# A seam between two batches' work is reordered, and the last chunk's tiles are taken singly, in a spectral mixer with two feed-forward layers

**Profile.** One profiled execution on the slowest core, in us unless ns is written; L12 is line 12 of the kernel. 1 busy time (PEld: TensorE's weight loads), 2 busy tenths in 40 slices (PEclk: granted clock), 3 DMA queues, 4 the chain that ended last, 5 costly groups with the idle time before them and its releaser, 6 DMA issues.

```text
span 1401.1 us, 22188 instructions
## 1 busy us (share of the span) xinstructions
PE 1356.1 (97%) x8652; PEld 1210.4 (86%) x8652; DVE 827.2 (59%) x1499; ACT 528.0 (38%) x957; POOL 349.6 (25%) x280
## 2 busy tenths in 40 slices
PE   7898899999999999999999999999999999999998
PEld 7667789898888899989888888988888989989887
DVE  4955687863445678864444568774445555555443
ACT  3373434433444344433444344444422232222221
POOL 2432246522222254432212154532200000000000
PEclk9999899999999999999999999999999999999999
DMA  7955537636445565554346475455333223231200
GB/s 181 225 159 174 159 108 183 158 84 169 118 134 151 142 157 138 145 125 133 105 131 189 111 186 137 124 130 153 88 102 91 66 55 91 61 72 42 61 16 23
DMA packets 291972, 170.88 MB, mean 122 GB/s; under 512 B 202640, under 2 KB 260500, under 8 KB 291628
## 3 DMA queue, kind: packets, MB, share of 16 engines
q1 hardware_dynamic: 271036, 140.55, 39.1%
q10 hardware_dynamic: 20832, 28.91, 6.6%
HBM read 100.59 MB, written 68.81 MB: 121 GB/s over the span
## 4 chain that ended last, share of the span: by engine, by line
PE 86%; DVE 9%; issue 2%; DMA 1%; ACT 1%; SPq 0%; POOL 0%; DVEq 0%; ACTq 0%; POOLq 0%
PE all_bank L104 16%; PE all_bank L105 15%; PE all_bank L106 15%; PE all_bank L1276 12%; PE all_bank L1278 12%; PE all_bank L1277 12%; DVE all_bank L983 1%; PE all_bank L1118 1%; PE all_bank L1189 1%; PE all_bank L1188 1%; DVE all_chunks L1007 1%; PE all_bank L1292 1%; DMA all_in<-in_x 1%; DVE all_turned_lo L994 1%; DVE pre_cross L889 1%
## 5 line engine op out<-in xcount | busy, mean ns | idle before, releaser
L1276 PE MATMUL all_bank<-all_w_parts,all_hidden_hi 128*128 128x256 f32 x1568 | 441.2, 281 | 0.0
L1278 PE MATMUL all_bank<-all_w_parts,all_hidden_hi 128*128 128x256 f32 x1568 | 440.3, 281 | 0.0
L1277 PE MATMUL all_bank<-all_w_parts,all_hidden_lo 128*128 128x256 f32 x1568 | 440.3, 281 | 0.0
L1000 DVE SCALAR_TENSOR_TENSOR all_hidden_lo<-all_bank,all_hidden_hi 128x512 fp32r<-128x512 f32 (+1 forms) x400 | 269.5, 680 | 279.4 <-ACT all_hidden_hi L762 278.7
L762 ACT ACTIVATE all_hidden_hi<-all_bank 128x512 fp32r<-128x512 f32 (+1 forms) x400 | 235.7, 589 | 430.6 <-PE all_bank L106 427.9
L104 PE MATMUL all_bank<-all_turned_lo,all_w_parts 128*128 128x512 f32 (+1 forms) x800 | 315.2, 394 | 8.1 <-DVE all_turned_lo L994 6.6
L105 PE MATMUL all_bank<-all_turned_hi,all_w_parts 128*128 128x512 f32 (+1 forms) x800 | 314.0, 392 | 0.0
L106 PE MATMUL all_bank<-all_turned_hi,all_w_parts 128*128 128x512 f32 (+1 forms) x800 | 313.6, 392 | 0.0
L1276 PEld LDWEIGHTS all_bank<-all_w_parts,all_hidden_hi 128*128 128x128 f32 x1568 | 295.3, 188 | 3.2 <-issue 1.0
L1277 PEld LDWEIGHTS all_bank<-all_w_parts,all_hidden_lo 128*128 128x128 f32 x1568 | 295.5, 188 | 2.0
L1278 PEld LDWEIGHTS all_bank<-all_w_parts,all_hidden_hi 128*128 128x128 f32 x1568 | 295.3, 188 | 0.0
(11 more groups left out here) (118 smaller groups left out, 1412.7 us busy)
## 6 DMA issues: line engine op xcount, KB each, us to landing
all_chunks<-tokens_scr SPq DMA_DIRECT2D x24, 512.0 KB, 4.3
out_y<-all_chunks SPq DMA_DIRECT2D x24, 512.0 KB, 3.1
x_scr<-all_xn SPq DMA_DIRECT2D x23, 512.0 KB, 2.9
all_blocks<-x_scr SPq DMA_DIRECT2D x184, 64.0 KB, 2.6
u_scr<-all_chunks SPq DMA_DIRECT2D x22, 512.0 KB, 3.4
all_blocks<-u_scr SPq DMA_DIRECT2D x176, 64.0 KB, 2.6
all_in<-a_scr SPq DMA_DIRECT2D x42, 224.0 KB, 3.9
c_scr<-all_out ACTq DMA_DIRECT2D x42, 224.0 KB, 2.6
```

The costliest lines, as they stand in the source:

```text
L1000: dve.scalar_tensor_tensor(hidden_lo[:, m, 0:w], ring[e % 4][:, 0:w], 0.0, hidden_hi[:, m, 0:w].bitcast(F32), ALU.max, ALU.subtract).then_ ...
L1276: pe.matmul(to, hidden_hi[:, m, token], lo, start=m == 0, stop=False)
L1277: pe.matmul(to, hidden_lo[:, m, token], hi, start=False, stop=False)
L1278: done = pe.matmul(to, hidden_hi[:, m, token], hi, start=False, stop=m == M - 1)
```

**Old kernel.**

- median of 3 runs: 1402.72 us (1400.5 to 1402.83)
- profiled execution: its own time, span: 1402.96 us, 1401.1 us
- busy: TensorE, VectorE, ScalarE, GpSimd: 97%, 59%, 38%, 25% of the span
- chain that ended last: PE 86%, VectorE 9%, issue 2%
- TensorE idle, longest kinds: 7.7 us for GpSimd's `part_lo` (2 times), 7.7 us for `direct` in batch 0 (13 times), 6.6 us for VectorE's `turned_lo` (7 times)
- an add of two tiles' sums (L1007), 147 times: 687 ns each

**Task.**

```python
def reference(x, filt_r, filt_i, U, V, w1_a, w2_a, gain, w1_b, w2_b):   # x: (4, 3136, 256) float32
    y = irfft(rfft(x, axis=1) * (filt_r + 1j * filt_i), n=3136, axis=1)
    h = y.transpose(0, 2, 1) @ U @ V                      # rank 32, along the sequence
    u = y + h.transpose(0, 2, 1)
    t = u + relu(u @ w1_a) @ w2_a                         # 256 -> 1024 -> 256
    xn = (t - mean(t)) / sqrt(var(t) + 1e-6) * gain       # over the last axis
    return t + relu(xn @ w1_b) @ w2_b
```

**Patch.** Columns 6 to 13 of batch 1 stand at places 0, 1, 3, 4, 5, 6, 7, 8 (before: 0, 1, 3, 4, 6, 7, 9, 10); the later stages keep their places. In round 0, chunk 1's turned operand is rounded, transposed and split at the third tile's place in place of the fourth's, and on VectorE ahead of that place's split of a late matrix piece. SyncE puts the loads of the first two columns ahead of chunk 1's tokens and the late matrix, and waits for chunk 0's tokens in between. The last chunk's normalised operand is turned ahead of the last tile of the chunk before; its two tiles' sums go to different banks, each is added and stored when it is done, and the second tile's two stores go out on two queues.

```diff
 EARLY = 6
+LATE_COLUMNS, FREQUENCIES_OF_1 = (0, 1, 3, 4, 5, 6, 7, 8), 20.5
...
     columns, frequencies_at, rows, done = {}, {}, {}, {}
     for b in range(1, B):
-        c0, gaps = (-1.5 * EARLY, (1.5, 2.5, 1.4)) if b == 1 else (PLACES * PER_BATCH * (b - 1) - 10, (1.4, 3.0, 1.4))
-        f0 = c0 + gaps[0] * (PAIRS - 1) + (10 if b == 1 else 6)
+        c0, gaps = 0 if b == 1 else PLACES * PER_BATCH * (b - 1) - 10, (1.4, 2.5 if b == 1 else 3.0, 1.4)
+        f0 = FREQUENCIES_OF_1 if b == 1 else c0 + gaps[0] * (PAIRS - 1) + 6
         r0 = f0 + gaps[1] * (PAIRS - 1) + 10
-        for i, (c, f, r) in enumerate(zip(spread(c0, gaps[0]), spread(f0, gaps[1]), spread(r0, gaps[2]))):
+        at = [*range(-EARLY, 0), *LATE_COLUMNS] if b == 1 else spread(c0, gaps[0])
+        for i, (c, f, r) in enumerate(zip(at, spread(f0, gaps[1]), spread(r0, gaps[2]))):
             if b > 1 or i >= EARLY:
                 columns[c] = b, i
...
         filled, hi_done, lo_done = mem.sem("filled"), mem.sem("hi_done"), mem.sem("lo_done")
         pair_summed, pair_taken = mem.sem("pair_summed"), mem.sem("pair_taken")
+        last_summed, last_taken = mem.sem("last_summed"), mem.sem("last_taken")
         tokens_loaded, tokens_stored = mem.sems("tokens_loaded", 4), mem.sems("tokens_stored", 4)
         stats_ready, stats_seen, moments_ready, var_ready, dev_ready = (mem.sem(n) for n in (
...
             def store_tokens(c):
                 s = c % 4
+                if c == CHUNKS - 1:
+                    sp.wait_ge(last_taken, 1)
+                    for low in range(2):
+                        sp.dma_start(out[low, FULL:N, :], tokens[s][low * REST:(low + 1) * REST, 0, :]).then_inc(tokens_stored[s], 16)
+                    sp.wait_ge(pair_taken, SUM["b", c, 0] + 1)
+                    sp.dma_start(out[2, FULL:N, :], tokens[s][0:REST, 1, :]).then_inc(tokens_stored[s], 16)
+                    return
                 sp.wait_ge(pair_taken, SUM["b", c, tiles(c) // 2 - 1] + 1)
-                if c == CHUNKS - 1:
-                    for low in range(2):
-                        rows = out[:, FULL:N, :].rearrange("(j l) p d -> l p j d", l=2)[low]
-                        sp.dma_start(rows, tokens[s][low * REST:(low + 1) * REST, 0:2, :]).then_inc(tokens_stored[s], 16)
-                    return
                 b, k = divmod(c, PER_BATCH)
                 rows = out[b, k * CHUNK:(k + 1) * CHUNK, :].rearrange("(p i) d -> p i d", i=NT)
...
             load_tokens(0)
             sp.wait_ge(matrix_split, 8)
+            transform(-4)
+            transform(-3)
+            sp.wait_ge(tokens_loaded[0], 16)
             load_tokens(1)
             load_late(0)
-            for g in range(-4, 0):
-                transform(g)
+            transform(-2)
+            transform(-1)
             for t in range(CHUNKS + 1):
                 for p in range(PLACES):
...
             for s in range(4):
                 last = [c for c in range(CHUNKS) if c % 4 == s]
-                sp.wait_ge(tokens_stored[s], 16 * (len(last) + (last[-1] == CHUNKS - 1)))
+                sp.wait_ge(tokens_stored[s], 16 * (len(last) + 3 * (last[-1] == CHUNKS - 1)))
         @block.scalar
...
                     transform(g + p)
                 for i in range(4):
-                    if t and i == 2:
+                    if 0 < t < CHUNKS and i == 2:
                         round_turned("x", t - 1)
-                    if t == 0 and i == 3:
+                    if t == 0 and i == 2:
                         round_turned("u", 1)
                     sums_out(g + 4 + i)
...
                     if 1 < t + 1 < CHUNKS and i == turned_at(t + 1):
                         round_turned("u", t + 1)
+                    if t == CHUNKS - 1 and i == 3:
+                        round_turned("x", t)
                     if t < CHUNKS and i == 1:
                         act.wait_ge(var_ready, t + 1)
                     sums_out(g + 12 + i)
                     transform(g + 12 + i)
+            c = CHUNKS - 1
+            act.wait_ge(pair_taken, SUM["b", c, 0] + 1)
+            act.dma_start(out[3, FULL:N, :], tokens[c % 4][REST:2 * REST, 1, :]).then_inc(tokens_stored[c % 4], 16)
         @block.gpsimd
...
                 dve.tensor_tensor(pair, sums(n), pair, ALU.add).then_inc(pair_taken, 1)
+            def take_last(i):
+                c = CHUNKS - 1
+                n, tile = SUM["b", c, 0], tokens[c % 4][:, i, :]
+                if i == 0:
+                    dve.wait_ge(last_summed, 1)
+                    dve.tensor_tensor(tile, sums(n)[:, 0, :], tile, ALU.add).then_inc(last_taken, 1)
+                else:
+                    dve.wait_ge(pair_summed, n + 1)
+                    dve.tensor_tensor(tile, sums(n + 1)[:, 1, :], tile, ALU.add).then_inc(pair_taken, 1)
             def mix(c):
                 dve.wait_ge(tokens_loaded[c % 4], 16 * (c // 4 + 1 + (c == CHUNKS - 1)))
...
                     transform(g + p)
                 for i in range(4):
-                    if t and i == 2:
+                    if 0 < t < CHUNKS and i == 2:
                         rest_of_turned("x", t - 1)
                     if t < CHUNKS and i % 2 and i < tiles(t):
                         take_first(t, i // 2)
+                    if t == 0 and i == 2:
+                        rest_of_turned("u", 1)
                     if t == 0:
                         split_late(0, 4 + i)
-                    if t == 0 and i == 3:
-                        rest_of_turned("u", 1)
                     if t == 1:
                         split_late(1, 2 * i)
...
                     if t < CHUNKS and i == 0:
                         variance(t)
-                    if t and i % 2 and i < tiles(t - 1):
+                    if t == CHUNKS - 1 and i == 3:
+                        rest_of_turned("x", t)
+                    if t == CHUNKS and i < 2:
+                        take_last(i)
+                    elif t and i % 2 and i < tiles(t - 1):
                         take("b", t - 1, i // 2)
                     if t < CHUNKS and i == 2:
...
                 token = slice(i * 128, (i + 1) * 128)
                 to = sums(n)[:, i % 2, :]
+                if x == "b" and c == CHUNKS - 1 and i == 1:
+                    pe.wait_ge(pair_taken, n)
+                    to = sums(n + 1)[:, 1, :]
                 for m in range(M):
                     if i == 0:
...
                 if i % 2:
                     done.then_inc(pair_summed, 1)
+                elif x == "b" and c == CHUNKS - 1:
+                    done.then_inc(last_summed, 1)
             def mix(c):
...
                         mix(t + 1)
                     transform(g + p)
-                if t and not by_memory("x", t - 1):
+                if t and t < CHUNKS and not by_memory("x", t - 1):
                     pe.wait_ge(xn_ready, NT * (t - 1) + tiles(t - 1))
                     turn("x", t - 1, xn)
...
                     pe.wait_ge(late_split, 2 * M)
                 for i in range(4):
+                    if t == CHUNKS - 1 and i == 3:
+                        pe.wait_ge(xn_ready, NT * t + tiles(t))
+                        turn("x", t, xn)
                     if t and i < tiles(t - 1):
                         second("b", t - 1, i)
```

**Forecast.** TensorE, busy in 97% of the span, bounds the kernel; its idle or slow stretches give 6.68 + 3.2 + 1.01 + 1.05 + 0.3 + 0.7 = 12.9 us, so 1402.7 - 12.9 = 1389.8 us, range 1387.5 to 1395.5.

**Effect.** Change in run time: -0.66%.

The changed kernel took 1392.68 us (median of 4 runs, 1391.3 to 1393.53), the kernel before 1401.93 us in the same comparison: a ratio of 0.9934, with a 95% interval of 0.9917 to 0.9951. That is 9.25 us less; the interval stands for 6.9 to 11.6 us. The forecast was 1389.8 us in a range of 1387.5 to 1395.5.

A forecast was written before the change was run, and what follows sets the result against it.

The forecast's parts named there:

- The main cause: Between chunks 0 and 1: TensorE's 6.68 us wait before a batch 1 column product comes from program order and goes.
- The columns' places: Between chunks 0 and 1: column products move up between the tiles' sums, each two places behind a finished rounding; no separate size.
- The prediction's count: At the moved column products of batch 1: the last one's input is split before TensorE comes to it.
- The clock's share: Behind the 6.68 us stall: half of 3.00 + 3.40 us at half the granted clock, 3.2 us, comes back.
- The seam's term: Between chunks 0 and 1: the 6.68 us stall and 3.2 us of half clock behind it are won.
- The forecast's rival: VectorE's late-matrix splits or loads come too late, stall and half clock move into chunk 1: about 1403 us; within 0.2%, 0.03.
- the 1.01 us for the first column's earlier input: Before the first column: putting the input loads first should remove TensorE's 1.01 us wait.
- The end's term: At the kernel's end: 1.05 us wait for the last chunk's operand, 0.3 shorter add, about 0.7 shorter store issue are won.

**Why the prediction was right, and where its sum was too large.**

**The main cause is one of program order at the seam, as forecast.** TensorE stood 6.68 us for a column product of batch 1 because ScalarE's program put that column's rounding behind the rounding of chunk 1's turned operand, and VectorE turned that operand only after the second pair of chunk 0's sums, although it had idled 3.33 us ahead of them. The change lets VectorE turn it in that gap. With this turn alone the kernel took 1395.50 us, a ratio of 0.9963 to the kernel before, 5.2 us; with the columns' new places alone 1398.46 us (0.9985, 2.1 us); with the new end alone 1398.18 us (0.9982, 2.5 us); with the new load order alone 1401.26 us (0.9998, nothing that can be measured). With all but the loads it took 1390.49 us (0.9930), with all of it 1392.68 us (0.9934). The turn is the largest part: the stretch between chunk 0's first column and chunk 1's second products got 8.2 us shorter with the whole change, 5.7 us with the turn alone and 2.2 us with the columns alone.

**The columns' places were judged rightly as help and not as cause.** Moved alone, they leave a stall of 4.36 us: the last column then waits for a bank that ScalarE empties behind the same rounding. With the turn moved and the columns left, 0.32 + 1.89 us of waits stay at the last two columns. Only both together bring the wait down to 0.56 us. The prediction's count, by which the last column's input is split before TensorE comes to it, missed by these 0.56 us.

**The clock's share was nearly right.** Behind the 6.68 us stall TensorE ran at a granted clock of 0.50 (the 1.2 GHz level) for 3.00 + 3.40 us; the prediction counted half of that, 3.2 us, as won. After the change chunk 1's first half runs at 1.00 (2.4 GHz). The 15 products behind the wait took 6.61 us before and 3.59 us after, so 3.0 us were won. With the end changed alone, the stall and the 0.50 behind it both stayed.

**The seam's term was sized a little too large.** The prediction gave it 6.68 + 3.2 = 9.9 us. The stretch from chunk 0's first column to chunk 1's second products went from 45.81 to 37.57 us, 8.2 us less. Of the 1.6 us that are missing, 0.56 are what stayed of the wait, 0.66 a new wait, 0.2 the clock's share, and 0.2 weren't followed. At the new wait TensorE, which reaches chunk 1 some 8 us sooner, needs the rests of chunk 1's hidden values, and VectorE takes these only behind chunk 0's normalisation, for which it waits for ScalarE's square root and the 1.28 us table load ahead of that. The forecast's rival also had a stall moving into chunk 1, but by splits of the late matrix or loads that come too late; TensorE waits for neither there. So the forecast foresaw the place and not the cause, and its sum had nothing for it.

**The step that failed is the 1.01 us for the first column's earlier input.** The wait is gone, but no gain can be measured: with the new load order alone the kernel took 0.9998 of the time before. In the traces with the new load order TensorE waits 1.91 and 2.27 us for chunk 0's tokens, with the old one 1.09 to 1.42: 0.5 to 1.2 us are paid back just ahead of the saving. From the start of chunk 0's mixing (its rank-32 product) to the first column the two traces with the new order took 13.17 and 13.78 us, the five with the old one 12.08 to 13.78. And the wait itself was a row of one execution. It stood in the only one of seven profiles in which chunk 0's first products ran at the full clock; in four others with the same load order (granted clock 0.50 to 0.65 there) the products take longer and the column's input is in time. The prediction took a wait off the path as if the rows around it were fixed.

**The end's term was about right**: 1.05 us of a wait for the last operand, 0.3 of a shorter add and 0.7 of a shorter issue of the last stores were forecast, 2.05 us, and 2.51 us were won in the traces from the last normalisation to the end of the span. The wait is gone, the add went from 0.69 to 0.42 us and the issue from 1.31 to 0.56 us, which makes 2.07 us; the rest wasn't followed. With the end changed alone the kernel took 1398.18 us, 2.5 us less.

**The sum.** The three mended terms, 8.2 + 2.5 + 0, make 10.7 us; the measured 9.25 us has an interval of 6.9 to 11.6 us, which holds that and not the 12.9 us of the prediction. The forecast time missed by less, 2.9 us, because it started from 1402.7 us and not from 1401.93. The two profiled spans differ by 10.1 us: 8.2 at the seam, 2.5 at the end, 1.5 by which the work ahead of chunk 0, which the change doesn't touch, happened to end sooner, less the 1.6 us that the changed kernel took longer from the start of chunk 0's mixing to the products behind the first column (0.6 us more of the wait for chunk 0's tokens, and 2.1 us of slower products, where the clock fell in it and not in the other, against 1.1 us that the first column's wait had taken), and less half a microsecond in small pieces. What remains between 10.7 and 9.25 is inside the interval and wasn't traced further.

**What to carry to other kernels.**

When the busiest engine waits, look past the engine that is named to the helper that was standing still, and ask what its program had told it to do first: here the cure was to put a transpose ahead of a wait on VectorE and ScalarE, with no work removed. Two orders that lean on each other (an input's rounding, a bank's copy out) had to be moved together here, since each alone left its own part of the wait. A short wait in a single profile, above all behind an idle stretch where the clock may fall, should be seen in a second profile before it enters a sum.

**What the runs showed of the hardware that was not expected.**

The clock at chunk 0's first products differs from execution to execution of the same instructions: in the five traces that have the same instructions up to there it was 1.00, 0.65, 0.52, 0.51 and 0.50. In all seven traces TensorE had idled twice just ahead of them, 1.09 to 2.27 us for the tokens and 1.72 or 1.73 us for the turned operand. Over the 16 products from there to the first column the granted clock was 1.00 in one trace (the shortest products, 0.39 us) and 0.50 to 0.69 in six (0.63 us), and neither the order of loads nor the length of the first wait sorts them: 1.31 us went with 1.00 and 1.32 us with 0.52, and the shortest, 1.09 us, with 0.51. The Trainium skill's page "TensorE: Matmul & The Clock Gate" says, in "What's actually happening", that the clock is gated by recent activity at moments not tied to the kernel's start, so that one kernel shows different numbers of slow products from run to run; these traces agree. The page has it of a kernel's first products; here it stands over 100 us behind the start, with some 2 us of TensorE's time at stake (3.51 us for the 16 products in the one trace, 5.6 to 6.1 us in four of the others).

The work of TensorE ahead of chunk 0, the same in all seven, reached the same point between 98.48 and 102.47 us, and the mean granted clock up to there sorts them: 0.98 in the earliest, 0.97 in the three between 99.78 and 100.42 us, 0.95 in the three from 100.96 us on. Whole executions go the same way: of 34 timed executions of the kernel before, the three fastest (1397.26 to 1398.4 us) had a mean granted clock of 0.995 or 0.996, and those above 1402 us (to 1404.3) 0.988 to 0.990. Single profiles of this kernel can so differ by 4 us ahead of any of TensorE's work that the change touches, more than the end's whole gain of 2.5 us. The stretches between two marks inside one trace repeat better: the seam took 45.81, 45.91 and 45.20 us in the three kernels that leave its turn and columns alone (in the third the clock came back sooner, 0.61 against 0.50 in the 6.4 us behind the stall), and 37.57 and 37.59 us in the two that change both.
